# Program placement of TensorE, first parts of the dense hidden layer in the drain, routing of token tile 8, identity turns, and the turns of a routed tile

**Trace summary.** One profiled execution on the slowest core, in us unless ns is written; L12 is line 12 of the kernel. 1 busy time (PEld: TensorE's weight loads), 2 busy tenths in 40 slices (PEclk: granted clock), 3 DMA queues, 4 the chain that ended last, 5 costly groups with the idle time before them and its releaser, 6 DMA issues.

```text
span 871.1 us, 13860 instructions
## 1 busy us (share of the span) xinstructions
PE 848.1 (97%) x4608; PEld 720.7 (83%) x4609; DVE 354.9 (41%) x936; ACT 270.5 (31%) x604; POOL 209.4 (24%) x233
## 2 busy tenths in 40 slices
PE   6999989999999999999999999999999999999997
PEld 3666669989989989998998998998888777777775
DVE  6778632222222222222222222223657533544861
ACT  4787711101110110110110110112334544655862
POOL 5559833050050050050041041042112001011010
PEclk9999999999999999999999999999999999999999
DMA  9864169806007007007000005002122625355931
GB/s 184 200 137 105 36 227 364 322 1 242 0 0 243 0 0 242 0 0 242 0 0 0 0 1 193 0 6 105 58 98 91 239 84 193 133 177 183 315 126 47
DMA packets 89951, 99.99 MB, mean 115 GB/s; under 512 B 53102, under 2 KB 53102, under 8 KB 89904
## 3 DMA queue, kind: packets, MB, share of 16 engines
q1 hardware_dynamic: 87376, 92.84, 34.3%
q0 software_dynamic: 2240, 6.58, 2.0%
q10 hardware_dynamic: 288, 0.00, 0.0%
HBM read 66.94 MB, written 33.26 MB: 115 GB/s over the span
## 4 chain that ended last, share of the span: by engine, by line
PE 91%; ACT 4%; issue 2%; DVE 1%; ACTq 1%; DMA 1%; SPq 0%; POOLq 0%; DVEq 0%
PE ps L1323 30%; PE ps L1336 30%; PE ps L1472 9%; PE ps L1460 6%; PE ps L1223 3%; PE ps L1247 3%; PE ps L1233 3%; ACT w_hi L750 2%; PE ps L1207 2%; PE ps L1403 1%; PE ps L1449 1%; PE ps L1443 1%; DMA qk<-in_q_dram 1%; PE ps L1395 1%; PE ps L1258 1%
## 5 line engine op out<-in xcount | busy, mean ns | idle before, releaser
L1323 PE MATMUL ps<-xt,w_hi 128*128 (+1 forms) x1008 | 258.0, 337 | 4.0 <-issue 2.3
L755 ACT ACTIVATE ht_hi<-ps 128x384 fp32r<-128x384 f32 x128 | 62.9, 492 | 428.4 <-PE ps L1323 428.4
L1323 PEld LDWEIGHTS ps<-xt,w_hi 128*128 128x128 f32 x1008 | 183.4, 189 | 6.8 <-issue 2.7
L1323 PE MATMUL ps<-xt,w_lo 128*128 (+1 forms) x504 | 169.4, 336 | 0.0
L1336 PE MATMUL ps<-w_hi,ht_hi 128*128 128x512 f32 x384 | 151.1, 394 | 0.0
L1336 PE MATMUL ps<-w_hi,ht_lo 128*128 128x512 f32 x384 | 150.3, 391 | 0.0
L1336 PE MATMUL ps<-w_lo,ht_hi 128*128 128x512 f32 x384 | 150.1, 391 | 0.0
L1002 DVE SCALAR_TENSOR_TENSOR ht_lo<-ps,ht_hi 128x384 fp32r<-128x384 f32 x128 | 71.2, 557 | 189.6 <-ACT ht_hi L755 189.6
L1058 DVE SCALAR_TENSOR_TENSOR y<-ps,pn,y 128x512 f32 (+1 forms) x84 | 63.1, 751 | 159.4 <-PE ps L1336 159.4
L650 POOL TENSOR_SCALAR w_hi<-raw 128x4096 fp32r<-128x4096 f32 x7 | 25.4, 3634 | 320.4 <-PE ps L1336 311.3
L1323 PEld LDWEIGHTS ps<-xt,w_lo 128*128 128x128 f32 x504 | 95.2, 189 | 0.0
(11 more groups left out here) (156 smaller groups left out, 993.2 us busy)
## 6 DMA issues: line engine op xcount, KB each, us to landing
raw<-in_moe_w_dram SPq DMA_DIRECT2D x48, 1024.0 KB, 5.4
sorted_x<-fill SPq DMA_DIRECT2D x8, 3096.0 KB, 17.8
xs<-sorted_x SPq DMA_DIRECT2D x17, 258.0 KB, 2.9
qk<-in_k_dram SPq DMA_DIRECT2D x16, 192.0 KB, 4.0
qk<-in_q_dram SPq DMA_DIRECT2D x16, 192.0 KB, 4.2
v_own<-in_v_dram SPq DMA_DIRECT2D x16, 192.0 KB, 3.1
v_near<-in_v_dram SPq DMA_DIRECT2D x16, 120.0 KB, 2.9
v_near<-in_v_dram SPq DMA_DIRECT2D x16, 40.0 KB, 3.4
```

The costliest lines, as they stand in the source:

```text
L755: a_.activation(ht_hi[:, f, :], ps[:, f % 2, 0:CH], ACT.Relu).then_inc(h_hi, 1)
L1323: last = t_.matmul(ps[:, f % 2, 0:CH], w[hf][:, d, fc], x_flat[:, x], start=(d == 0 and z == 0), stop=(d == DT - 1 and z == 2))
```

**Old kernel.**

- time, median of 3 runs: 872.48 us (872.22 to 873.96)
- the profiled execution's own time: 873.06 us
- its span: 871.1 us
- busy PE (matmul): 848.1 us, 97%
- busy PEld (weight load): 720.7 us, 83%
- busy DVE / ACT / POOL: 354.9 / 270.5 / 209.4 us
- chain that ended last: PE 91%, ACT 4%, issue 2%, DVE 1%
- dense hidden, L1323, of the chain: 30%
- dense output, L1336, of the chain: 30%
- routed output and hidden, L1472 and L1460, of the chain: 9% and 6%

**Reference program.**

```python
def reference(**kw):
    attn_out = _attn_ref(...)           # B, H, S, D = 2, 8, 768, 64; global keys (8) plus a local window (96), with a bias by distance
    x = np.ascontiguousarray(attn_out.transpose(0, 2, 1, 3)).reshape(B * S, H * D)   # 1536 tokens x 512
    x = _moe_ref(x=x, **moe_kwargs)
    return _moe2_ref(x=x, **moe2_kwargs)

def _moe_ref(x, domain_probs, w1, w2):  # 4 experts, all of them for every token, F = 1024
    p = domain_probs / (domain_probs.sum(-1, keepdims=True) + 1e-09)
    for e in range(E):
        h = np.maximum(x @ w1[e], 0.0)
        out += p[:, e:e + 1] * (h @ w2[e])

def _moe2_ref(x, w_gate, w_output_gate, w1, w2):   # 8 experts, one of them for each token, F = 1024
    logits = x @ w_gate
    e_idx = np.argmax(logits, axis=1)
    logits_s = logits - logits.max(-1, keepdims=True)
    probs = np.exp(logits_s)
    probs /= probs.sum(-1, keepdims=True) + 1e-09
    gate_w = probs[np.arange(N), e_idx]
    eom = 1.0 / (1.0 + np.exp(-(x @ w_output_gate)))
    for e in range(E):
        mask = e_idx == e
        h = np.maximum(x[mask] @ w1[e], 0.0)
        out[mask] = gate_w[mask, None] * eom[mask, e, None] * (h @ w2[e])
```

**Modification.**

- TensorE's program behind the first chunk becomes a function `rest()` that is called inside each arm; nothing of TensorE's program follows the join.
- In the drain of attention, ScalarE's and VectorE's parts of the first two hidden units are placed at steps NT + 3 and NT + 4, ahead of the last group's copy, instead of after all steps.
- Token tile 8 (`EARLY` = 8) is turned, gated and ranked between the hidden units of the last chunk; the count that decides how many late tiles the first load waits for is taken with it. The four second-half weight parts of routed expert 0 are split in chunk 2 instead of chunks 2 and 3.
- TensorE turns the identity 16 times before its first real turns; the 12 identity turns behind those of the first routed tile become 12 matmuls of 256 columns.
- In a routed tile the turns of the first hidden half come two matmuls earlier, and the turns of the next tile's rows come directly behind those of the second hidden half.

The diff, where the code of `rest()` that is only moved and indented is left out:

```diff
@@ -310,6 +310,7 @@
 
     BIAS_AT = {1: 0, 3: 1}
     KEYS_AT = 2
+    DRAINED = (NT + 3, NT + 4)
 
     def all_pairs(body):
 
@@ -391,7 +392,7 @@
             return raw_w1[:, t, :], w1_hi[par][:, t, :], w1_lo[par][:, t, :]
         return raw1[:, t, :], w2_hi[par][:, t, :], w2_lo[par][:, t, :]
 
-    SECOND_AT = {c: {1: DT + 2 * (c - 2), 2: DT + 2 * (c - 2) + 1} for c in (2, 3)}
+    SECOND_AT = {f: DT + f for f in range(FT)}
     EARLY = 2 * TT // 3
     LATE = TT - EARLY
 
@@ -704,6 +705,13 @@
     def _(act):
         a_ = nc.scalar
 
+        def hidden_hi(at, between={}, units=range(FT)):
+            for f in units:
+                act.wait_ge(hidden, at * FT + f + 1)
+                a_.activation(ht_hi[:, f, :], ps[:, f % 2, 0:CH], ACT.Relu).then_inc(h_hi, 1)
+                for step in between.get(f, ()):
+                    step()
+
         def body(g, n, last):
             at = back(g, n, LAG_NORM)
             if at is not None:
@@ -722,6 +730,8 @@
                 if at >= 2:
                     act.wait_ge(mixed, at - 1)
                 a_.activation(p_t[:, at % 2, 0:cols], ps[:, 4, 0:cols], ACT.Copy).then_inc(p_copied, 1)
+            if last and n in DRAINED:
+                hidden_hi(0, {}, [DRAINED.index(n)])
             at = back(g, n, LAG_OUT)
             if at is not None and at % CT == CT - 1:
                 grp = at // CT
...
@@ -767,7 +770,7 @@
         flag = act.value_load(narrow_i[0:1, 0:1], min_val=0, max_val=1)
         with act.If(flag == 1):
             all_pairs(body)
-            hidden_hi(0)
+            hidden_hi(0, {}, range(len(DRAINED), FT))
         with act.Else():
             wide_pairs(act, wide_body)
             act.wait_ge(w_in[0], 32)
@@ -800,9 +803,14 @@
             hidden_hi(at)
         act.sem_inc(wr_hi, DT)
         for c in range(CHUNKS):
-            hidden_hi((2 * E - 1) * CHUNKS + c, SECOND_AT.get(c, {}))
+            between = {}
+            if c == CHUNKS - 2:
+                between = {f: [lambda i=i: part_hi(0, 0, i)] for f, i in SECOND_AT.items()}
+            if c == CHUNKS - 1:
+                between = {0: [lambda: copy_x2(EARLY)], 1: [lambda: gates_copy(EARLY)], 2: [lambda: gates(EARLY)]}
+            hidden_hi((2 * E - 1) * CHUNKS + c, between)
             for k in range(c * CT, (c + 1) * CT):
-                if k >= 1:
+                if k >= 1 and k - 1 != EARLY:
                     copy_x2(k - 1)
                     gates_copy(k - 1)
                     if k == TT - 1:
@@ -932,6 +940,15 @@
             then(v_.reciprocal(probs_sum[:, 1, :], probs_sum[:, 0, :]))
             then(v_.tensor_tensor(pn[:, :, :].rearrange("p e t -> p t e"), probs[:, :, :],
                                   probs_sum[:, 1, :].unsqueeze(2).to_broadcast([P, TT, E]), ALU.mult))
+
+        def hidden_low(at, between={}, units=range(FT)):
+            for f in units:
+                dve.wait_ge(h_hi, at * FT + f + 1)
+                v_.scalar_tensor_tensor(out=ht_lo[:, f, :], in0=ps[:, f % 2, 0:CH], scalar=0.0,
+                                        in1=ht_hi[:, f, :].bitcast(F32), op0=ALU.max,
+                                        op1=ALU.subtract).then_inc(h_lo, 1)
+                for step in between.get(f, ()):
+                    step()
 
         def body(g, n, last):
             if last and n == NT + 2:
@@ -959,6 +976,10 @@
                 v_.tensor_scalar(rinv[:, 0, par, cols], rsum[:, par, cols], EPS, None, ALU.add).then_inc(eps_added, 1)
             if at is not None:
                 invert(at, cols, par)
+            if last and n in DRAINED:
+                if n == DRAINED[0]:
+                    dve.sem_inc(h_lo, 2)
+                hidden_low(0, {}, [DRAINED.index(n)])
             at = back(g, n, LAG_OUT)
             if at is not None and at % CT == CT - 1:
                 grp = at // CT
@@ -996,15 +1017,6 @@
...
@@ -1031,8 +1043,7 @@
         done = steps[0]
         with dve.If(flag == 1):
             all_pairs(body)
-            dve.sem_inc(h_lo, 2)
-            hidden_low(0)
+            hidden_low(0, {}, range(len(DRAINED), FT))
         with dve.Else():
             dve.wait_ge(consts, 3)
             v_.tensor_copy(lane[:, 0:1], few_i[:, ER + TT:ER + TT + 1]).then_inc(lane_set, 1)
@@ -1094,7 +1105,7 @@
         def give_slots(k):
 
             dve.wait_ge(ranked, k + 1)
-            if k == EARLY + 1:
+            if k == EARLY:
                 then(v_.tensor_scalar(need_f[:, 0:1], ps[:, 6, ER:ER + 1], float(P), -16.0 * (LATE - 1), ALU.is_ge, ALU.mult))
             v_.tensor_tensor(slots8[:, k, :], ps[:, 6, 0:ER], onehot[:, k, :], ALU.mult).then_inc(slot_read, 1)
             dve.wait_ge(slot_read, k + 1)
...
         for c in range(CHUNKS):
             at = (2 * E - 1) * CHUNKS + c
-            hidden_low(at, SECOND_AT.get(c, {}))
+            between = {}
+            if c == CHUNKS - 2:
+                between = {f: [lambda i=i: part_lo(0, 0, i)] for f, i in SECOND_AT.items()}
+            if c == CHUNKS - 1:
+                between = {1: [lambda: give_slots(EARLY - 1), lambda: choose(EARLY)], 2: [lambda: give_slots(EARLY)]}
+            hidden_low(at, between)
             for t in range(CT):
                 k = c * CT + t
                 add_rows(at, c, E - 1, t)
                 if k == TT - 1:
                     give_slots(k - 2)
-                if k >= 1:
+                if k >= 1 and k - 1 != EARLY:
                     choose(k - 1)
-                if 2 <= k < TT - 1:
+                if 2 <= k <= EARLY:
                     give_slots(k - 2)
         choose(TT - 1)
...
@@ -1193,6 +1209,12 @@
     @block.tensor
     def _(pe):
         t_ = nc.tensor
+
+        def spin_wide(bank, n):
+
+            for j in range(n):
+                w = w1_hi[0][:, j % DT, :]
+                t_.matmul(ps[:, bank, 0:TW], w[:, j % 6 * P:(j % 6 + 1) * P], w[:, 0:TW], start=True, stop=True)
 
+        def turn_x2(t):
+
+            pe.wait_ge(y_added, CT + (2 * E - 1) * TT + t + 1)
+            if t >= 1:
+                pe.wait_ge(x2_copied, t)
+            for d in range(DT):
+                last = t_.transpose(ps[:, 5, d * P:(d + 1) * P], y1[:, t, d * P:(d + 1) * P], ident[:, :])
+            last.then_inc(x2_turned, 1)
+
+        def hidden_units(at, hf, b, cc, done=0, between={}):
 
             for f in range(done, FT):
                 pe.wait_ge(h_lo, at * FT + f + 1)
@@ -1323,6 +1354,8 @@
                         last = t_.matmul(ps[:, f % 2, 0:CH], w[hf][:, d, fc], x_flat[:, x],
                                          start=(d == 0 and z == 0), stop=(d == DT - 1 and z == 2))
                 last.then_inc(hidden, 1)
+                for step in between.get(f, ()):
+                    step()
 
         def mix_hidden(at, hf, t, inside=None):
...
+        def rest():
...
+            def rank_of(t):
+
+                pe.wait_ge(chosen, t + 1)
+                if t >= 1:
+                    pe.wait_ge(tallied, t)
+                    pe.wait_ge(slot_read, t)
+                if t == EARLY:
+
+                    pe.wait_ge(tallied, t + 1)
+                    t_.matmul(ps[:, 6, ER:ER + 1], ones[:, :], tally[:, t + 1, 0:1], start=True, stop=True)
+                t_.matmul(ps[:, 6, 0:ER], ones[:, :], tally[:, t, :], start=True, stop=False)
+                t_.matmul(ps[:, 6, 0:ER], before[:, :], onehot[:, t, :], start=False, stop=True).then_inc(ranked, 1)
+
+            pe.wait_ge(w_split, 2 * E)
+            pe.wait_ge(consts, 4)
+            for c in range(CHUNKS):
+                at = (2 * E - 1) * CHUNKS + c
+                between = {}
+                if c == CHUNKS - 1:
+                    between = {0: [lambda: turn_x2(EARLY)], 1: [lambda: rank_of(EARLY - 1), lambda: gates_of(EARLY)],
+                               2: [lambda: rank_of(EARLY)]}
+                hidden_units(at, 1, c // 2, c % 2, 0, between)
+                for t in range(CT):
+                    k = c * CT + t
+                    mix_hidden(at, 1, t, k - 1 if k >= 1 and k - 1 != EARLY else None)
+                    if 2 <= k <= EARLY or k == TT - 1:
+                        rank_of(k - 2)
+                    if k >= 1 and k - 1 != EARLY:
+                        gates_of(k - 1)
+            turn_x2(TT - 1)
+            gates_of(TT - 1)
+            rank_of(TT - 2)
+            spin(3, 18)
+            rank_of(TT - 1)
+            pe.wait_ge(tallied, TT)
+            t_.matmul(ps[:, 7, TT * 2 * ER:TT * 2 * ER + ER], ones[:, :], tally[:, TT, :], start=True, stop=True).then_inc(counted, 1)
+
+
+            def turn_tile(s):
+                pe.wait_ge(xs_in, 16 * (s + 1))
+                for d in range(DT):
+                    last = t_.transpose(ps[:, 5, d * P:(d + 1) * P], xs[:, d * P:(d + 1) * P], ident[:, :])
+                last.then_inc(xs_turned, 1)
+
+            def turn_hidden(s, j):
+                pe.wait_ge(hr_relu, s * 2 + j + 1)
+                for f in range(FT):
```

(94 more changed lines are left out.)

**Predicted.** TensorE, busy for 97% of the span, was taken to bound the kernel where the change acts. The terms summed as 4.2 + 1.7 + 0.5 + 0.3 + 2.0 + 0.3 = 9.0 us, giving 863.5 us, range 860.8 to 868.0.

**Effect.** Run time went down by 1.1%.

The changed kernel takes 863.91 us (median of 4 runs, 861.8 to 866.37), the kernel before 873.2 us beside it (872.22 to 873.96): ratio 0.989, 95% interval 0.987 to 0.991. That is 9.3 us less by the medians and 9.6 by the ratio (7.9 to 11.4 by its interval). Its profiled execution took 864.36 us, with a span of 862.4 us against 871.1.

The account below looks back on a forecast made before the run.

Parts of the forecast that it names:

- The end of the arm: Behind the first dense chunk: 2.33 us of issue and 1.85 us of slow matmuls both go, 4.2 us.
- The slow matmuls: The 48 matmuls right behind the arm's idle time take 10.19 us against 8.34 later; this 1.85 us goes too.
- The drain: End of attention: TensorE's 1.72 us wait for VectorE's low part, behind the last group's copy, nearly all goes: 1.7 us.
- The start: First 10 turns, 2.40 us: identity turns ahead may quicken them, but ScalarE's copies keep their pace; 0.5 us, an estimate.
- The routing of token tile 8: Before the routed stage: scattering tile 8 earlier frees the first routed load by some 0.3 us.
- The routed tiles: Sooner and joined turns in routed tiles: 2.0 us over 8 tiles without weight parts, 0.3 us for 7 with parts.
- waits on the ReLU: In the 8 routed tiles without weight parts, some wait for the ReLU cuts the gain from 2.7 to 2.0 us.
- The seven tiles with parts: Routed tiles where ScalarE splits weight parts: sooner turns gain nothing or lose 0.1 us each; counted 0.3 us in all.

**Why the prediction was right, and where its steps were not.**

The forecast was 863.5 us, 9.0 us less; measured were 863.91 us, and the traces of the kernel before and of the changed kernel (the pair, below) lie 8.7 us apart. The main cause is the place of TensorE's program: with everything behind the first dense chunk inside the arm, and nothing else changed, the kernel before took 869.12 us instead of 872.82; by the ratio that is 4.1 us less (2.5 to 5.7). That is nearly half of the gain. The rest is 1.8 us in the drain and about 2.6 us in the routed tiles.

**The end of the arm: 4.2 us forecast.** The forecast had TensorE run straight on, without the idle time behind the first chunk and without the slow matmuls behind that. The pair shows 2.50 us for the gap and 1.69 us for the 48 matmuls (10.19 us in the chain before, 8.34 now); alone it was worth 4.1 us. Size and place were right. What was not foreseen is what the gap is made of. It is the wait for the code behind the join while the DMA engines are full: with that code behind the join again, the gap was 1.60 us at 340 GB/s of loads, and it vanished when the loads and fills of that moment were held back (6 GB/s). The traces have a packet of 16 KB on an instruction queue (q8) that belongs to it. In all five traces with a gap (1.60 to 2.38 us) it begins only 0.3 to 1.0 us before the first chunk ends and takes 1.0 us, and the next matmul follows 1.6 to 1.7 us behind its end. With the loads held back it begins 3.3 us before the chunk ends, and nothing of it shows. With the code in the arm no such packet runs there, though the loads do. Why it begins later under load is not shown. VectorE, leaving its own arm under the same load, stood 6.38 us, and on quiet queues 2.46 us, those for TensorE's data; it lay off the path. By the Trainium skill, "Runtime: NRT & Kernel Launch", section "Instruction fetch mechanics", engines fetch their instructions by DMA, prefetch is sequential, and a taken branch to a place that isn't there yet stalls for that fetch. The traces agree: the packet runs there, and the gap of 1.60 to 2.38 us stands, only where the code lies behind the join, and they add that on quiet queues this stall did not show.

**The slow matmuls.** The forecast took them as following from the idle time in front. That link was not borne out as it stood: the idle time by its size alone does not bring them. An idle time of 2.70 us made by hand at the same place left the next 48 matmuls at 8.62 us; so did gaps of 1.60 us, and of 2.35 us with the drain's wait of 1.72 us ahead of it (8.61 and 8.59 us). Yet all three traces of the kernel before in which the gap stands (two of it unchanged, one with identity turns added) have the stretch at half clock, and the one with the code in the arm, which also has the drain's wait, has not. No trace has the slow stretch there without the gap. So the 1.7 us went with the gap where they were, and the timed 4.1 us fit both together, though 2.5 us, the gap alone, lies at the edge of their interval; what else makes the clock fall there is open. Up to that point the kernel with gap and drain's wait both back differs from the kernel before only in the identity turns at the start, and those alone did not take the slow matmuls away (10.17 us with them).

**The drain: 1.7 us forecast, 1.79 measured.** The wait of 1.72 us for VectorE's low part is gone, and in the trace it returned at exactly 1.72 us where the first two units' parts were put behind the drain again. No run timed this part alone.

**The start: 0.5 us forecast for the identity turns; this step failed.** The pair shows 0.85 us, but it is not theirs. Added alone to the kernel before they were worth nothing (872.89 us against 872.95), and without them the changed kernel took 864.12 us. In the changed kernel's trace the ten real turns behind them took 1.42 us instead of 2.40; in the kernel before with the identity turns added they took 2.40 as without. And where they were quicker, ScalarE's copies still set the first score (10.91 with the identity turns, 10.92 without), and the clock stood at half again from about 9 us, behind a wait of 1.29 us for a load. Window by window (busy times, then granted clock, DMA share and GB/s), the changed kernel:

```profile
10.00:15.00 5.00, 4.09 (x16) 2.11 (x16) 2.28 (x12) 1.90 (x8) 0.77 (x2) 0.50 1.30 204
16.00:18.00 2.00, 2.00 (x14) 0.98 (x13) 1.63 (x11) 1.75 (x7) 1.35 (x4) 1.00 1.34 215
```

and the same code at the start, in the kernel whose routed turns were put back:

```profile
10.00:21.00 11.00, 10.32 (x40) 5.52 (x40) 6.39 (x33) 5.83 (x21) 5.05 (x11) 0.50 1.29 203
```

The low stretch ended near 16 us in one and near 22 us in the other, and the last product of attention came at 112.38 and 114.80 us. In the six traces of the changed kernel and of kernels derived from it that have the identity turns it came at 112.4 to 114.8 us; in four traces without them always at 112.9 to 113.2, and in the kernel before with nothing but the identity turns added at 113.1. The 0.85 us of the pair are a lucky member of that spread.

**The routing of token tile 8: 0.3 us forecast; it does not show in the pair, and is about 0.5 us where the clock is full.** The step was that tile 8, scattered earlier, lets the first routed load go sooner. In the pair TensorE does not wait for that load: the first routed turn stands 0.28 us behind the last ranking matmul in both traces, with TensorE's own matmul as releaser. The stretch from the last dense chunk to the first routed matmul went from 29.70 to 30.02 us. But in both a stretch of half clock, about 3 us long, slows the 18 identity turns that fill this time (3.55 us before, 3.82 changed), so the rows are there in time. Where the clock is full they take 2.16 us, and then the kernel before does wait for the rows. Its second trace, and the changed kernel without the identity turns at the start:

```profile
667.00 0.63 PE L1443 MATMUL ps<-ident,xs 128*128 128x128 f32 x4 [0.80 <-DMA xs<-sorted_x]
...
660.29 0.63 PE L1457 MATMUL ps<-ident,xs 128*128 128x128 f32 x4 [0.28 <-PE ps L1427]
```

There the stretch is 28.88 us in the one trace of the kernel before, and 28.34 or 28.35 in the three traces with tile 8 early and the clock full: 0.5 us, what that wait is shorter by. So the mechanism was right and the condition was missing: it pays only where nothing else hides the load, and less than what the clock takes or gives there (up to 2.9 us between traces). The 12 wide matmuls in place of the identity turns changed nothing: from the first routed turn to the first routed matmul it is 2.13 us before and 2.14 after.

**The routed tiles: 2.3 us forecast, 2.6 measured.** The eight tiles without weight parts, most of 12.82 us before, take about 12.47: 0.27 to 0.36 us less each, 2.6 in all, and put back the turns gave 12.82 again. The forecast summed 0.34 each and then took off 0.7 us for waits on the ReLU; that term was mis-sized, since such waits cost these tiles nothing. The seven tiles with parts were put at 0.3 us together, with no reason but that they gain nothing or lose 0.1 us each: the very first won 0.36 us and the six others lost 0.01 to 0.10 each, nothing in sum. The two moves of the turns were only tried together, so the share of each is not shown. The table of waits of TensorE's weight loads over the routed stage (us in total, times, longest) shows the exchange; before:

```profile
PEld ps L1472 <- issue: 4.8, 9, 0.6
PEld ps L1449 <- ACT hs L821: 3.8, 6, 1.0
PEld ps L1472 <- DVE hst_lo L1140: 3.1, 6, 0.5
```

and changed:

```profile
PEld ps L1463 <- ACT hs L829: 8.3, 15, 1.5
```

The 15 waits ahead of the output matmuls, 9 of them under "issue" and 6 under VectorE, are gone. In their place stand longer waits for the ReLU, and matmuls of TensorE hide these except in six tiles with parts (3.9 us in all), where ScalarE is late by its weight parts.

**The sum** agreed to 0.3 us in the traces also because errors cancelled: start and routing together were forecast at 0.8 us and came out at 0.5 in the pair (0.85 won by chance, 0.32 lost), and 0.4 us were lost behind the last matmul, which no part of the forecast held.

**What to carry to other kernels.**

Where an engine's program leaves a branch, look at what the DMA queues do at that moment: put the code that runs next inside the arm, or keep large loads and fills away from the exit, and check every engine, as one off the path can hide a far longer stall. Before counting a stretch of slow clock as won, see whether it stands in several traces and whether the idle time in front of it, made by hand, brings it back. Identity turns ahead of a stage which then waits for another engine bought nothing here; a turn moved up by two matmuls is worth just the wait that stood behind it, and only in tiles where the engine in between is on time.

**What the hardware showed that was not expected.**

- Leaving an arm took TensorE no time that shows at 6 GB/s of DMA traffic, and 1.60 to 2.38 us with 361 to 373 GB/s in the gap; VectorE stood 5.7 to 6.4 us with the loads running and 2.5 us, for data, without them.
- In five traces the first matmul of the code behind the join started 1.6 to 1.7 us after a packet of 16 KB on the instruction queue q8 had ended, whether the gap was 1.60 or 2.38 us.
- 2.70 us of idleness amid dense matmuls left TensorE's granted clock at 1.00 (its high level, 2.4 GHz); a gap of 2.33 or 2.38 us in the kernel before, and of 1.81 us with identity turns added to it, was followed by some 3.4 us at 0.50 (1.2 GHz), in each of these traces.
- The same code at the start, at full or half clock for a longer or shorter time, moved the end of the attention stage by 2.4 us between kernels, and the stretch around the routing by 2.9 us: more than most parts of this change are worth.
